# Attention prologue: the loads of the first three head pairs reordered over two queues, and the identity given a semaphore of its own

**Profile.** The page is one execution under the profiler, slowest core; times in us unless marked ns, Lnnn a source line. Parts: engine busy times, 40 slices in busy tenths (PEclk is TensorE's granted clock), DMA queues, the critical chain, the costliest instruction groups (busy, mean ns, idle before and its releaser), DMA issues.

```text
span 901.9 us, 16371 instructions
## 1 busy us (share of the span) xinstructions
PE 824.3 (91%) x5833; PEld 707.4 (78%) x5834; DVE 540.3 (60%) x835; ACT 399.9 (44%) x686; POOL 332.6 (37%) x440
## 2 busy tenths in 40 slices
PE   3888887999999999999999999717999999999996
PEld 2766766898998999999999899515888888888884
DVE  1899887875566566566566656394462544625621
ACT  3677775554343433433434424234352553525521
POOL 4988885433334234334333333211211212112121
PEclk9798999999999999999999999957999999999998
DMA  9799980200000000000000300325542625526110
GB/s 189 176 216 195 202 149 20 88 28 25 11 2 1 36 1 1 35 0 0 35 0 0 128 1 1 129 77 190 187 155 100 221 86 187 163 88 223 39 44 32
DMA packets 89025, 78.03 MB, mean 87 GB/s; under 512 B 64014, under 2 KB 68622, under 8 KB 88976
## 3 DMA queue, kind: packets, MB, share of 16 engines
q1 hardware_dynamic: 81968, 57.97, 24.2%
q0 software_dynamic: 3680, 11.02, 3.5%
q10 hardware_dynamic: 3328, 8.39, 2.9%
HBM read 67.91 MB, written 10.49 MB: 87 GB/s over the span
## 4 chain that ended last, share of the span: by engine, by line
PE 81%; DVE 12%; ACT 3%; issue 1%; DMA 1%; SPq 1%; POOL 1%; POOLq 0%; DVEq 0%; ACTq 0%
PE psum L1256 21%; PE psum L1343 14%; PE psum L1360 14%; PE psum L1241 7%; PE psum L1243 7%; PE psum L1242 7%; PE psum L1352 2%; PE psum L1271 2%; PE psum L1331 1%; DVE probs L872 1%; DVE sum_l L876 1%; DVE max_l L869 1%; ACT probs L668 1%; DVE probs_d L886 1%; PE psum L1265 1%
## 5 line engine op out<-in xcount | busy, mean ns | idle before, releaser
L1256 PE MATMUL psum<-w_out,g_hi 128*128 128x512 f32 x576 | 181.3, 395 | 2.0 <-POOL g_lo L578 2.0
L576 POOL TENSOR_SCALAR g_hi<-turns 128x384 fp32r<-128x384 f32 x96 | 54.4, 567 | 265.0 <-DVE turns L944 262.6
L734 ACT ACTIVATE angle<-angle 128x384 f32<-128x384 f32 x96 | 50.4, 525 | 221.1 <-DVE angle L939 221.1
L1241 PE MATMUL psum<-x_hi,w_in 128*128 128x384 f32 x384 | 132.2, 344 | 2.7 <-DVE turns L944 1.5
L1243 PE MATMUL psum<-x_hi,w_in 128*128 128x384 f32 x384 | 129.9, 338 | 0.0
L1242 PE MATMUL psum<-x_lo,w_in 128*128 (+1 forms) x384 | 128.5, 335 | 0.0
L1256 PEld LDWEIGHTS psum<-w_out,g_hi 128*128 128x128 f32 x576 | 107.1, 188 | 20.6 <-POOL g_lo L578 2.9
L944 DVE TENSOR_TENSOR turns<-angle,psum 128x384 f32<-128x384 f32 x96 | 53.2, 554 | 110.8 <-ACT angle L736 110.2
L1343 PE MATMUL psum<-w,xg_hi 128*128 128x512 f32 x352 | 113.2, 403 | 1.4 <-DVE xg_lo L1074 1.4
L1360 PE MATMUL psum<-w,hT_hi 128*128 128x512 f32 x352 | 114.1, 405 | 0.0
L1256 PE MATMUL psum<-w_out,g_lo 128*128 128x512 f32 x288 | 113.7, 395 | 0.0
(11 more groups left out here) (155 smaller groups left out, 1320.2 us busy)
## 6 DMA issues: line engine op xcount, KB each, us to landing
raw_e<-in_moe_w_dram SPq DMA_DIRECT2D x64, 512.0 KB, 5.6
q_nat<-in_q_dram SPq DMA_DIRECT2D x32, 144.0 KB, 4.1
k_nat<-in_k_dram SPq DMA_DIRECT2D x32, 144.0 KB, 4.7
v_grp<-in_v_dram SPq DMA_DIRECT2D x16, 288.0 KB
x_rows<-x SPq DMA_DIRECT2D x18, 256.0 KB, 2.1
v_win<-in_v_dram SPq DMA_DIRECT2D x64, 70.0 KB
raw<-in_moe_w_in_dram ACTq DMA_DIRECT2D x8, 512.0 KB, 5.5
raw<-in_moe_w_out_dram ACTq DMA_DIRECT2D x8, 512.0 KB, 3.5
```

The costliest lines, as they stand in the source:

```text
L576: pool.tensor_scalar(g_hi[r][:, :], turns[r][:, :], 1.0, 1.0, ALU.mult, ALU.mult).then_inc(ghi_done, 1)
L734: act.activation(angle[r][:, :], angle[r][:, :], ACT.Abs).then_inc(act_step, 1)
L1241: pe.matmul(ps_h[r][:, 0:BT], w_in[:, 0, k, cut], hi, start=k == 0, stop=False)
L1256: ins = pe.matmul(ps_acc[t][:, :], g[r][:, cut], w_out[:, f, a, :], start=f == 0 and g is g_hi and a == 0, stop=f == FC - 1 and g is g_lo)
```

**Starting point.**

| quantity | value |
|---|---|
| median of 3 runs | 911.01 us (906.82 to 912.79) |
| profiled execution | 903.62 us, span 901.9 us |
| granted TensorE clock, mean | 0.961 |
| busy: PE, DVE, ACT, POOL | 91%, 60%, 44%, 37% of the span |
| DMA packets | 89025, of them 64014 under 512 B |

**Computes.**

```python
# attention, 32 heads of 576 x 64; x has 2304 tokens of 512
q_d, k_d, v_d = (t.reshape(B, H, Sd, 4, D).mean(axis=3) for t in (q, k, v))
out_up = np.repeat(sm_attn(q_d, k_d, v_d), 4, axis=2)
mask = np.abs(pos[:, None] - pos[None, :]) < 4
scores = np.where(mask, scale * np.matmul(q, k.transpose(0, 1, 3, 2)), -1e9)
attn_out = out_up + softmax(scores) @ v
# first feed-forward: 512 -> 2048 -> 512
h = x @ w_in
x2 = (h * np.cos(h)) @ w_out
# second: each token goes to the one of 8 experts with the largest logit
logits = x2 @ w_gate
out[mask_e] = gate_w[mask_e, None] * (np.maximum(x2[mask_e] @ w1[e], 0.0) @ w2[e])
```

**Change tried.** Before the loop SyncE now issues q of pair 0, then q and k of pair 1, then the values of pair 0; k of pair 0 is issued by ScalarE. The values of pair 1 are issued behind q and k of pair 2, which still wait for the turns of pair 0. The gate weights, the first load before, come one step later. The first weight piece is issued by ScalarE after its copies of pair 0 instead of at the start. GpSimd signals the float32 identity as soon as it is made; TensorE waits for that at the start and for all constants ahead of the first local scores.

```diff
@@ -263,6 +263,7 @@
         pe_passed = sem("pe_passed")
         const_step = sem("const_step")
         consts = sem("consts")
+        ident_ready = sem("ident_ready")
         split_hi = sem("split_hi")
         split_lo = sem("split_lo")
         turned = sem("turned")
@@ -393,12 +394,13 @@
 
         @block.sync
         def _(sp):
-            sp.dma_start(wg[:, :, :], moe2_w_gate.rearrange("(c p) e -> p c e", p=P)).then_inc(wg_in, 16)
-
-            def load_qk(i, par):
-                for nat, src in ((q_nat, q_heads), (k_nat, k_heads)):
-                    for h in range(2):
-                        sp.dma_start(nat[par][:, :, h, :], src[i, h, :, :, :]).then_inc(qk_in[par], 16)
+            def load_q(i, par):
+                for h in range(2):
+                    sp.dma_start(q_nat[par][:, :, h, :], q_heads[i, h, :, :, :]).then_inc(qk_in[par], 16)
+
+            def load_k(i, par):
+                for h in range(2):
+                    sp.dma_start(k_nat[par][:, :, h, :], k_heads[i, h, :, :, :]).then_inc(qk_in[par], 16)
 
             def load_v_groups(i, par):
                 sp.dma_start(v_grp[par][:, :, :, :].rearrange("p h c n -> p (h c) n"), v_groups[i, :, :, :]).then_inc(vg_in[par], 16)
@@ -414,15 +416,22 @@
                                      v_windows(i, h, b0 + inner, 2 * SETS - 1)).then_inc(vw_in[par], 16)
                     sp.dma_start(v_win[par][rows, :, edge, :], v_window(i, b0 + edge)).then_inc(vw_in[par], 16)
 
-            for i in range(2):
-                load_qk(i, i)
-                load_v_groups(i, i)
-                load_v_windows(i, i)
+            load_q(0, 0)
+            load_q(1, 1)
+            load_k(1, 1)
+            load_v_groups(0, 0)
+            load_v_windows(0, 0)
 
             for i in range(-2, PAIR_ALL - 2):
                 if i + 4 < PAIR_ALL:
                     sp.wait_ge(turned, 4 * (i + 3))
-                    load_qk(i + 4, i % 2)
+                    load_q(i + 4, i % 2)
+                    load_k(i + 4, i % 2)
+                if i == -2:
+                    load_v_groups(1, 1)
+                    load_v_windows(1, 1)
+                if i == -1:
+                    sp.dma_start(wg[:, :, :], moe2_w_gate.rearrange("(c p) e -> p c e", p=P)).then_inc(wg_in, 16)
                 if i >= -1:
                     sp.wait_ge(vd_done, i + 2)
                     if i + 3 < PAIR_ALL:
@@ -491,6 +500,7 @@
             chain(pool.memset(ident[:, :], 0.0))
             chain(pool.affine_select(out=ident[:, :], in_=ident[:, :], compare_op=ALU.not_equal, fill=1.0,
                                      base=0, pattern=[[-1, P]], channel_multiplier=1))
+            pool.sem_inc(ident_ready, 1)
             chain(pool.memset(ident_b[:, :], 0.0))
             chain(pool.affine_select(out=ident_b[:, :], in_=ident_b[:, :], compare_op=ALU.not_equal, fill=1.0,
                                      base=0, pattern=[[-1, P]], channel_multiplier=1))
@@ -695,7 +705,8 @@
                 at_least(act, h_done, FC * (j - 1))
                 act.activation(x_hi[par][:, k, :], xT[:, k, bass.ds(j * BT, BT)], ACT.Copy).then_inc(xs_hi, 1)
 
-            load_piece(0)
+            for h in range(2):
+                act.dma_start(k_nat[0][:, :, h, :], k_heads[0, h, :, :, :]).then_inc(qk_in[0], 16)
             for i in range(-2, LAST):
                 if i + 2 < PAIR_ALL:
                     turn_copy(i + 2, 0)
@@ -710,6 +721,8 @@
                 if i + 2 < PAIR_ALL:
                     turn_copy(i + 2, 2)
                     turn_copy(i + 2, 3)
+                if i == -2:
+                    load_piece(0)
                 if 0 <= i < PAIR_ALL:
                     pT_down_copy(i)
                 n = i + 1
@@ -1115,7 +1128,7 @@
 
         @block.tensor
         def _(pe):
-            pe.wait_ge(consts, 2)
+            pe.wait_ge(ident_ready, 1)
 
             def turn(i, hf):
 
@@ -1211,6 +1224,8 @@
                 if i + 2 < PAIR_ALL:
                     turn(i + 2, 0)
                     turn(i + 2, 1)
+                if i == -1:
+                    pe.wait_ge(consts, 2)
                 if 0 <= i + 1 < PAIR_ALL:
                     score_local(i + 1)
                 if i >= 1:
```

**Predicted.** Start bound by waiting for pair 1's k, then attention paced by VectorE with DMA engines just as full; -5.3 + 0.3 + 0.5, about -4.5 us of 911, gives 906.5 us, range 901.5 to 911.5.

**Effect.** The edit saved 0.63% of the run time.

| | before | after |
|---|---|---|
| median | 910.24 us (20 runs) | 903.66 us (20 runs) |
| ratio, 95% interval | | 0.9937 (0.9918 to 0.9956) |
| profiled execution, span | 903.62 us, 901.9 us | 902.01 us, 900.3 us |
| pair 0's turns start | 7.83 us | 6.51 us |
| pair 1's turns start | 14.52 us | 9.60 us |

The change makes the kernel 0.6% faster. The ratio times 910.24 is 904.5, so 5.7 us, between 4.0 and 7.5. The difference of the medians is 6.6; the ratio compares fast executions alone and so leaves out two of the kernel before, at 966.06 and 1368.05 us. The profiled execution of the kernel before, 903.62 us, was shorter than all 20 timed ones (904.56 and more), so the two profiled executions lie only 1.6 us apart.

The account below looks back on a forecast made before the run.

Parts of the forecast that it names:

- the small terms of the sum: Behind the prologue: +0.3 and +0.5 us of loss, from pair 2's late q and k and from full DMA queues.
- Pair 1's k is what the prologue waits for: Prologue: pair 1's turns wait until 14.52 us for k, TensorE free about 4 us; VectorE's first reduction only at 17.85.
- Bytes divided by 183 GB/s give the landing: Prologue loads: 1.18 MB ahead of pair 1's turns at 183 GB/s take 6.4 us, plus about 2 for start and landing.
- Pair 1's k lands at 8.5 to 9 us, pair 0's turns and copies end near 9.5 and are the later of the two, and the reduction follows near 12.5: Prologue: pair 0 lands near 6, local scores start near 10.5, the first reduction comes 5 to 5.5 us earlier.
- The constants are made by 7.5 us, and the wait for them costs nothing in its new place: Prologue: GpSimd has the constants at about 7.5 us; waiting for all ends before local scores near 10.5, costing nothing.
- Up to 0.5 us is lost at pair 2, and full DMA queues return 0.5 to 1 us: Pair 2's q and k, wanted near 15.6, come at 15 to 16; full queues later give back 0.5 to 1 us.
- the sum of -5.3, +0.3 and +0.5 us: Whole kernel: earlier first reduction, loss at pair 2 and loss to full DMA queues, together about -4.5 us of 911.
- The feed-forward parts move forward as a block: Behind attention: the feed-forward parts are unchanged and only start earlier; no size of their own given.
- The rival: Attention, DMA full from 46 us: late loads eat the lead, 3 us of new waits, 914 us; slower by over 1% 0.03.

**Why the prediction was right.**

The prediction was 906.5 us (901.5 to 911.5) and a gain of 4.5 us; measured were 903.66 us and a gain of 5.7 us (4.0 to 7.5). That interval holds both the 4.5 us and the 4.95 us of lead told below, so the small terms of the sum are judged by the traces and not by the time. The main cause of the gain is the order of the loads: q and k of the second head pair (pair 1) are moved ahead of the values of the first (pair 0), so TensorE no longer stands idle for them, and VectorE, which paces attention, starts its first reduction at 12.90 instead of 17.85 us.

- *Pair 1's k is what the prologue waits for.* Right. With the order alone changed in the kernel before, the first reduction came at 13.91, 3.94 of the 4.95 us, and the time fell to 0.9970 of before (0.9952 to 0.9989). With the order alone undone in the changed kernel it came at 16.07, and the ratio was 0.9984 (0.9966 to 1.0003).
- *Bytes divided by 183 GB/s give the landing.* Right in kind. With the first weight piece of 0.52 MB back at the start, and the issuing of the q and k loads untouched, pair 1's k landed at 11.43 us and the reduction came 1.85 us later; 0.52 MB at 183 GB/s would be 2.8. The rule had no room for a case that the runs showed: with pair 0's values issued right behind its q, pair 0 landed at 8.99 instead of 6.51 us, though its bytes were asked for as early.
- *Pair 1's k lands at 8.5 to 9 us, pair 0's turns and copies end near 9.5 and are the later of the two, and the reduction follows near 12.5.* Right, 0.4 us early. From pair 0's turns to the reduction it took 6.39 us in the changed kernel, 6.41 with TensorE waiting for all constants and 6.38 with the order alone changed: a fixed chain of turns, copies and scores, in which pair 1's k costs nothing. Its start is set by pair 0, which the prediction put near 6 and which started at 6.51; its copies ended at 9.46. Before the change the same stretch took 10.02 us. So the 4.95 us are 3.63 from the wait for pair 1 and 1.32 from pair 0's turns, which start at 6.51 instead of 7.83.
- *The constants are made by 7.5 us, and the wait for them costs nothing in its new place.* Right for the wait, but the prediction didn't price what moving it brings. Back at the start it held TensorE until 7.25 us, and the reduction came 0.76 us later. The 7.5 is misread: the 7.46 in that row is how long the engine had been idle, and not the time at which GpSimd signalled. In the kernel before GpSimd's last such instruction ends at 7.06, and what the turns waited for until 7.83 was data.
- *ScalarE's queue.* With k of pair 0 on SyncE's queue instead, the reduction came at 12.83 us: the second queue is worth nothing up to there.
- *Up to 0.5 us is lost at pair 2, and full DMA queues return 0.5 to 1 us.* The wait at pair 2 came (0.72 us), but off the path: VectorE's first step takes 7.70 us with it and without. (With k of pair 0 on SyncE's queue that wait was 1.68 us, and the step took 8.14.) No loss to full queues was seen. In the profiled execution the lead is 4.95 us at the first reduction and 4.96 at the sixteenth. So of the sum of -5.3, +0.3 and +0.5 us the first term was 0.35 too large and the other two did not come.
- *The feed-forward parts move forward as a block.* This is the step that single executions don't show. The changed kernel's two profiled executions took 902.01 and 905.42 us with first reductions at 12.90 and 13.00. Right behind attention TensorE's clock was granted at 0.50 in both, and the first product of the feed-forward part started at 149.77 and 151.97, against 152.64 in the kernel before: of leads of 4.95 and 4.85 us, 2.1 and 4.2 were gone. 2.1 and 2.3 of them went behind the sixteenth reduction: from there to the first product it took 15.27 and 15.51 us, and 13.17 to 13.18 in the three profiles of any kernel that kept full clock there. The other 1.9 of the second went in its last five attention steps, at 0.96 to 1.00 of the clock, where small VectorE instructions met GpSimd's. From the first product to the end they took another 1.3 and 2.5 us longer than the kernel before; where was not followed. The timed gain of 5.7 us (4.0 to 7.5) holds the 4.95, so over 20 executions no such loss is seen, but one of under 1 us would not be. Whether the change makes a stretch at half clock more frequent was not tried. Its four slowest timed executions (906.22 to 908.70 us) have the four lowest mean granted clocks (0.946 to 0.950); no execution of the kernel before that was timed beside the experiments has less than 0.956, but those belong to another series.

The rival, that loads issued later would come late for every pair and cost 914 us, did not come about: the time is 903.66 us, and between the first and the sixteenth reduction of the first profiled execution nothing of the lead was lost. Of the 1.9 us lost there in the second, the part in its last three steps (8.04 instead of 7.62 us each) is time of VectorE's own instructions and no wait for loads; the two steps before were not taken apart.

**What to carry to other kernels.**

Before a software pipeline starts, list what its first step of the pacing engine needs and load only that first; bytes issued ahead of it delay the start, also from another queue, and here 0.52 MB cost 1.85 us. Then look for what stands in front of the first instruction: once the data came at 6.51 us, a semaphore that covers more constants than it uses cost 0.76 us; while the data came at 7.83, behind the constants, it stood in nobody's way (read from the rows, not tried alone). A gain in a prologue is read from the start of the pacing engine's first instruction, which came within 0.10 us in two executions of the changed kernel, while its whole executions spread over 8 us.

**What was not expected of the hardware.**

- The granted clock decides which engine paces a step of attention, from VectorE's first reduction for one pair to that for the next. At full clock steps took 7.2 to 9.0 us with VectorE on the path; those at 0.51 to 0.53 took 10.2 to 10.4 us, and TensorE was busy throughout (10.30 of 10.30 us in one). At the seam between attention and feed-forward TensorE had been busy 2.57 of 4 us at full clock just before the level fell to 0.50; the kernel before shows 2.57 of 4 as well, 4 us later, and kept full clock. The Trainium skill, "TensorE: Matmul & The Clock Gate", section "What's actually happening", has two levels, 1.2 and 2.4 GHz, set by how busy the engine was. The levels agree with the rows (0.50 and 1.00 of 2.4 GHz), but nothing in the traces foretold which execution would fall.
- Values issued right behind q of pair 0 delayed pair 0 by 2.5 us, more than q and k of pair 1 in the same place did, while the DMA engines moved 167 GB/s in the first 15 us instead of 190. What in the shape of these loads does it is open; it was not tried.
- A VectorE instruction of 0.17 us took 0.35 or 0.52 in 95 of 121 places, all of them with a GpSimd instruction beside it that ended just before it did. In late attention steps at full clock this goes with 8.04 us a step instead of 7.62. Why some executions run in one pattern and some in the other was not tried.
